# Value matmuls of a sink-window attention as two column tiles of 64 queries

## The chip, the cores and the metric

The kernel runs on one core of one Trainium2 chip. The metric is the device time of one execution in microseconds (us). Every difference is against the kernel before the change.

## What is computed

Attention with 2 batches, 8 heads, 768 positions and 64 values per head, in which a query sees the last 128 positions and the first 4 (the sinks). Two networks follow on the 1536 x 512 result: one with a rational function between its products, one with a squared ReLU.

```python
scores = scale * np.matmul(q, k.transpose(0, 1, 3, 2))
keep = (pos[None, :] < 4) | ((rel >= 0) & (rel < 128))
a = np.exp(np.where(keep, scores, -1e9) - max)        # max over the row
attn = np.matmul(a / (a.sum(-1) + 1e-9), v)           # 2 x 8 x 768 x 64
h = x @ w_in; P = a0 + a1*h + a2*h**2 + a3*h**3
x = (P / (1 + |b0|*|h| + |b1|*h**2 + 1e-6)) @ w_out   # 512 -> 2048 -> 512
h = np.maximum(x @ w_in2, 0); out = (h * h) @ w_out2
```

## The kernel before

The attention runs over 12 query blocks of 128 positions (6 per batch), and in each over four pairs of heads. A step of this loop is a *slot*; the 48 pairs give slots 0 to 47, and seven more finish the pipeline (`SLOTS`). In slot s TensorE computes the scores of pair s, transposes the weights of pair s - 3 (`turn_p`), and multiplies those of pair s - 4 with the values (`weigh_values`). VectorE adds the mask and finds the maximum, ScalarE takes the exponential and copies the transposed weights from PSUM to `pt_sb`. The order on each engine is written out by hand, and semaphores tie the engines together.

A block sees its own and the previous key block, so a pair has two slots of keys (`slots`), except in blocks 0 and 6, the first of each batch, which have one. The third block of a batch and those after it (`FAR`, eight in all) don't hold the sinks in their window: their sink weights are gathered in `p_cat` (ScalarE and VectorE), transposed (`turn_sinks`), copied to `pst_sb` by ScalarE, and multiplied with the sinks' values (`weigh_sinks`), all heads of a bank in one matmul. Columns 64 and 65 of the values hold ones, so that column 64 of a head's output is the softmax's sum; `normalise` (VectorE) divides by it. `turn_x` transposes the normalised block, and ScalarE and VectorE split it into `x_hi` and `x_lo` for the networks.

A value matmul holds the transposed weights of 128 queries as its stationary operand (f32) and streams 65 columns of its own head and 65 of the next head's, which go to spare columns of the bank and are never read (`own_and_spare`; a ninth head of zeros follows the eighth). Four heads share one PSUM bank; two banks alternate (`O_BANK`, `O_RING`).

The scores use f32r operands, each split in a high and a low part: three products. They hold the two heads of a pair in the two halves of the array's rows. GpSimd makes the splits: of keys and queries of block i (`split_k`, `split_q`), and between the blocks, of the weights of the networks (`split_weights`), 19 tiles in the loop in the order of `W_ORDER`. The SP queue issues all loads: keys and queries of block i, values of block i - 1 (behind a wait on `pv_done`), then weight tiles into a ring of four (`RAWS`, behind waits on `w_lo`). `up` and `down1_tile` are the products of the first network; the first four `up` lie between the last slots, and from there the networks fill the rest of the span.

Of the kernel before, what the change touches and what calls it, by code (L numbers as in the profile page):

```python
# [20 lines left out]
def sink_attention_two_mlps(nc: bass.Bass, n_sink, q_f, k_f, v_t, v_sink, w_in_1, w_out_1,  # L21
# [11 lines left out]
    HEADS = 2 * PAIRS  # L33
    NT = NB // BATCH
    SEQ = NT * BLK
    D = v_t.shape[2] // HEADS
    VD = D + 2
# [22 lines left out]
    with ctx:  # L60
        def sb(name, shape, dt=f32, scope=ctx):
            return scope.enter_context(nc.sbuf_tensor(name, shape, dt))
# [19 lines left out]
        q_hi = sb("q_hi", [128, QB, PAIRS, BLK], f32r, scope=att)  # L82
        q_lo = sb("q_lo", [128, QB, PAIRS, BLK], f32r, scope=att)
        k_hi = sb("k_hi", [128, KB, PAIRS, SEG], f32r, scope=att)
        v_sb = sb("v_sb", [128, KB, HEADS + 1, VD], scope=att)

        vs_raw = sb("vs_raw", [3 * SR, BATCH, VD], scope=att)
        own_head = sb("own_head", [3 * SR, HEADS], scope=att)
# [176 lines left out]
        @block.sync  # L265
        def _(sp):
            def load_qk(i):
                if i == LOADS:
                    sp.wait_ge(first_split, 4)
                elif i > LOADS:  # L270
                    sp.wait_ge(k_split, i - LOADS)
                sp.dma_start(k_raw[:, i % LOADS], k_f[i]).then_inc(k_in[i % LOADS], 16)
                if i > LOADS:
                    sp.wait_ge(q_split, i - LOADS)
                sp.dma_start(q_raw[:, i % LOADS], q_f[i]).then_inc(q_in[i % LOADS], 16)

            def load_v(i):
                b, t = divmod(i, NT)
                if i >= KB - 1:
                    sp.wait_ge(pv_done, PAIRS * (i - KB + 2))  # L280
                sp.dma_start(v_sb[:, i % KB, 0:HEADS, 0:D],
                             v_t[b, t * BLK:(t + 1) * BLK, :].rearrange("p (h d) -> p h d", d=D)).then_inc(v_in[i % KB], 16)

            def load_weights(m, f):
                n = w_tile(m, f)
                if n >= RAWS:
                    sp.wait_ge(w_lo, n - RAWS + 1)
                src = (w_in_1, w_out_1, w_in_2, w_out_2)[m]
                sp.dma_start(raw[:, n % RAWS], src[f, :, :]).then_inc(raw_in[n % RAWS], 16)

            for j in range(4):
                dst, src = ((k_raw, k_f), (q_raw, q_f))[j % 2]
                sp.dma_start(dst[:, 0, HALVES[j // 2]], src[0, :, HALVES[j // 2]]).then_inc(first_in[j], 16)  # L293
            load_qk(1)
            load_v(0)
            for part in range(3):
                sp.dma_start(vs_raw[part * SR:(part + 1) * SR, :, 0:D], v_sink.rearrange("b p d -> p b d")).then_inc(vs_in, 16)
            load_v(1)
            sp.dma_start(coef[:, 0:4], coef_a.partition_broadcast(128)).then_inc(coef_in, 16)
            sp.dma_start(coef[:, 4:6], coef_b.partition_broadcast(128)).then_inc(coef_in, 16)  # L300
            n = 0
            for i in range(2, NB):
                load_qk(i)
                if i > 2:
                    load_v(i - 1)
                while n < min(FT + FREE, 2 * (i - 1)):
                    load_weights(*W_ORDER[n])
                    n += 1
            load_v(NB - 1)
            for m, f in W_ORDER[n:]:  # L310
                load_weights(m, f)

            for n in range(NC * 4):
                sp.wait_ge(o_copied[n % 4], n // 4 + 1)
                sp.dma_start(out[n * 128:(n + 1) * 128, :], out_tile(n)).then_inc(stored[n % 4], 16)
            for j in range(4):
                sp.wait_ge(stored[j], 16 * NC)
# [3 lines left out]
        def _(pool):  # L321
# [95 lines left out]
            for i in range(2, NB):  # L417
                split_k(i)
                split_q(i)
                while w < min(FT + FREE, 2 * (i - 1)):  # L420
                    split_weights(*W_ORDER[w])
                    w += 1
            for m, f in W_ORDER[w:]:
# [4 lines left out]
        def _(pe):  # L428
# [44 lines left out]
                        last = nc.tensor.transpose(ps[:, bank, c:c + BLK], p_sb[:, i % PB, 2 * g + a, j, 0:BLK], ident[:])  # L473
                last.then_inc(p_turned, 1)

            flat = ps[:].rearrange("p b c -> p (b c)")

            def weigh_values(p):
                i, g = divmod(p, PAIRS)
                half = p // 2  # L480
                bank = O_BANK + half % O_RING
                slots = window(i)[1]
                pe.wait_ge(pt_ready, p + 1)
                if g == 0:
                    pe.wait_ge(v_in[i % KB], 16 * (i // KB + 1))
                    if i == 0:
                        pe.wait_ge(zeros_ready, 1)
                if half >= O_RING and p % 2 == 0:
                    pe.wait_ge(xn_ready, half - O_RING + 1)
                for a in range(2):  # L490
                    h = 2 * g + a
                    c = (h % 4) * VD
                    for j, slot in enumerate(slots):
                        end = i not in FAR and h % 4 == 3 and j == len(slots) - 1

                        own_and_spare = flat[:, bank * CH + c:bank * CH + c + 2 * (4 * VD - c)].rearrange("p (j k) -> p j k", j=2)[:, :, 0:D + 1]
                        last = nc.tensor.matmul(own_and_spare, pt_sb[:, p % 2, a, j, :], v_sb[:, slot, h:h + 2, 0:D + 1],  # L497
                                                start=(h % 4 == 0 and j == 0), stop=end, skip_group_check=True)
                last.then_inc(pv_done, 1)

            def turn_sinks(k):
# [7 lines left out]
            def weigh_sinks(k):  # L509
                pe.wait_ge(pst_ready, k + 1)  # L510
                if k == 0:
                    pe.wait_ge(vs_split, 1)
                i = FAR[k]
                for u in range(2):
                    bank = O_BANK + (2 * i + u) % O_RING
                    nc.tensor.matmul(ps[:, bank, 0:4 * VD], pst_sb[:],  # L516
                                     vs_sb[:, i // NT, 4 * u:4 * u + 4, :].rearrange("p h d -> p (h d)"),
                                     start=False, stop=True, skip_group_check=True).then_inc(o_done, 1)

            def turn_x(i):  # L520
                pe.wait_ge(xn_ready, 2 * (i + 1))
# [86 lines left out]
            for s in range(SLOTS):  # L608
# [4 lines left out]
                    keep_busy(5, O_BANK)  # L613
                if 3 <= s < PAIRS_ALL + 3:
                    turn_p(s - 3)
                if 4 <= s < PAIRS_ALL + 4:
                    weigh_values(s - 4)
                if s in X_SLOTS:
                    turn_x(X_SLOTS.index(s))
                if g == 2 and i - 1 in FAR:  # L620
                    turn_sinks(FAR.index(i - 1))
                if g == 3 and i - 1 in FAR:
                    weigh_sinks(FAR.index(i - 1))
                if s in FIRST_UPS:
                    up(0, FIRST_UPS.index(s))

# [178 lines left out]
        def _(dve):  # L805

            nc.vector.memset(fl(idle[:]), 0.0).then_inc(idle_ready, 1)
            nc.vector.memset(v_sb[:, :, :, D:VD], 1.0)
            nc.vector.memset(v_sb[:, :, HEADS, 0:D], 0.0)
            nc.vector.memset(q_one[:], Q_ONE).then_inc(zeros_ready, 1)  # L810

            for j in range(4):
# [5 lines left out]
            def normalise(half):  # L818
# [3 lines left out]
                dn = den[:, 4 * u:4 * u + 4]  # L822
                if i in FAR:
                    dve.wait_ge(o_done, 2 * FAR.index(i) + u + 1)
                else:
                    dve.wait_ge(pv_done, 2 * (half + 1))
                nc.vector.tensor_scalar(dn, o[:, :, D], 1e-9, None, ALU.add).then_inc(den_step, 1)
                dve.wait_ge(den_step, 2 * half + 1)
                nc.vector.reciprocal(dn, dn).then_inc(den_step, 1)
# [192 lines left out]
```

## Time and profile before

| | |
|---|---|
| time, median of 3 runs | 646.59 us (646.58 to 647.2) |
| the profiled execution's own time | 643.8 us |
| its span, first to last instruction | 642.1 us |
| TensorE busy | 633.6 us (99%) |
| VectorE, ScalarE, GpSimd busy | 386.2, 325.4, 177.0 us |

The profile is of one execution. Matmuls overlap in the array and their ends are modelled, so a TensorE that reads busy isn't one at its peak; the distance from one start to the next tells more. PE stands for TensorE's matmuls, PEld for its weight loads, DVE for VectorE, ACT for ScalarE, POOL for GpSimd, and L497 is line 497 of the kernel.

### The profile page before, as it was taken

What the parts mean: (1) busy time and instruction counts of PE and PEld (TensorE: products, weight loads), DVE (VectorE), ACT (ScalarE), POOL (GpSimd) and SP (SyncE); (2) the same over time, 40 slices, a digit from 0 to 9 for tenths busy, and PEclk for the clock granted to TensorE, in tenths of its full rate; (3) what the DMA queues carried; (4) which work ended last, traced back from release to release, by engine and by line L of the source; (5) the groups of instructions that cost most, each with busy time, mean ns of one, the idle gap of its engine ahead of it and who ended that gap; (6) DMA issues with size and microseconds to landing.
All of it is one profiled execution on the core that took longest, in us unless ns stands there. A gap on an engine that the chain in (4) does not pass through costs nothing.

```text
span 642.1 us, 8757 instructions
## 1 busy us (share of the span) xinstructions
PE 633.6 (99%) x3230; PEld 527.4 (82%) x3230; DVE 386.2 (60%) x744; ACT 325.4 (51%) x592; POOL 177.0 (28%) x190
## 2 busy tenths in 40 slices
PE   9899998999999999999999999999999999999997
PEld 7788887888888888888888888888888888888886
DVE  4656654799997999887999856444332222222222
ACT  5776775688875777666777632222222222222212
POOL 8999971122300000000000468885200000000000
PEclk9999999999999999999999999999999999999999
DMA  7444533021110000000000123331010000010001
GB/s 202 130 147 140 169 112 100 4 63 50 51 33 1 0 2 1 1 1 0 2 0 2 49 69 97 98 99 50 1 65 1 1 0 1 0 67 0 2 0 66
DMA packets 27739, 30.08 MB, mean 47 GB/s; under 512 B 14640, under 2 KB 15152, under 8 KB 27696
## 3 DMA queue, kind: packets, MB, share of 16 engines
q1 hardware_dynamic: 27696, 29.52, 15.0%
q8 instruction: 26, 0.43, 0.3%
q14 instruction: 17, 0.14, 0.1%
HBM read 26.36 MB, written 3.15 MB: 46 GB/s over the span
## 4 chain that ended last, share of the span: by engine, by line
PE 95%; POOL 2%; DVE 2%; DMA 1%; issue 0%; ACT 0%; SPq 0%; POOLq 0%
PE ps L557 40%; PE ps L575 20%; PE ps L597 20%; PE ps L497 6%; PE ps L473 3%; PE ps L448 3%; PE ps L524 1%; DMA k_raw<-in_k_f_dram 1%; POOL q_lo L368 1%; POOL k_lo L359 0%; POOL vs_f L385 0%; DVE x_lo L910 0%; DVE xn L833 0%; SPq L293 0%; PE ps L516 0%
## 5 line engine op out<-in xcount | busy, mean ns | idle before, releaser
L557 PE MATMUL ps<-x_hi,wi_hi 128*128 128x512 f32 x384 | 150.1, 391 | 0.0
L557 PE MATMUL ps<-x_hi,wi_lo 128*128 128x512 f32 x384 | 150.0, 391 | 0.0
L557 PE MATMUL ps<-x_lo,wi_hi 128*128 128x512 f32 x384 | 149.4, 389 | 0.0
L953 DVE TENSOR_TENSOR g_lo<-pv,g_hi 128x512 fp32r<-128x512 f32 x48 | 36.3, 757 | 172.1 <-ACT g_hi L780 172.1
L780 ACT ACTIVATE g_hi<-pv 128x512 fp32r<-128x512 f32 x48 | 30.4, 633 | 198.3 <-PE ps L597 190.4
L575 PE MATMUL ps<-g_hi,wo 128*128 128x512 f32 x384 | 126.7, 391 | 0.0
L597 PE MATMUL ps<-wo,g_hi 128*128 128x512 f32 x384 | 126.0, 390 | 0.0
L557 PEld LDWEIGHTS ps<-x_lo,wi_hi 128*128 128x128 f32 x384 | 72.5, 189 | 15.3
L575 PEld LDWEIGHTS ps<-g_hi,wo 128*128 128x128 f32 x384 | 72.1, 188 | 15.6 <-issue 0.7
L557 PEld LDWEIGHTS ps<-x_hi,wi_lo 128*128 128x128 f32 x384 | 72.1, 188 | 15.1
L597 PEld LDWEIGHTS ps<-wo,g_hi 128*128 128x128 f32 x384 | 72.1, 188 | 15.0
L557 PEld LDWEIGHTS ps<-x_hi,wi_hi 128*128 128x128 f32 x384 | 72.1, 188 | 14.8
L575 PE MATMUL ps<-g_lo,wo 128*128 128x512 f32 x192 | 74.7, 389 | 0.0
L597 PE MATMUL ps<-wo,g_lo 128*128 128x512 f32 x192 | 74.7, 389 | 0.0
L412 POOL TENSOR_SCALAR wi_hi<-raw 128x512 fp32r<-128x512 f32 x32 | 19.9, 622 | 192.5 <-PE ps L575 185.2
L852 DVE CUSTOM_DVE_ANT_0 p_sb<-ps,mask 128x264 f32<-128x264 f32 (+1 forms) x96 | 35.4, 406 | 36.8 <-PE ps L448 36.8
L414 POOL TENSOR_TENSOR wo<-raw,wo 128x512 fp32r<-128x512 f32 x32 | 43.0, 1344 | 41.2 <-DVE g_lo L928 39.5
L738 ACT ACTIVATE g_hi<-pv 128x512 fp32r<-128x512 f32 x48 | 30.4, 633 | 46.8 <-DVE pv L887 28.2
L497 PE MATMUL ps<-v_sb,pt_sb 128*128 128x130 f32 x352 | 47.6, 276 | 0.6 <-DVE xn L833 0.5
L414 POOL TENSOR_TENSOR wi_lo<-raw,wi_hi 128x512 fp32r<-128x512 f32 x32 | 47.0, 1469 | 2.7
L949 DVE TENSOR_TENSOR pv<-qs 128x512 f32<-128x512 f32 x48 | 47.2, 982 | 0.0
L497 PEld LDWEIGHTS ps<-v_sb,pt_sb 128*128 128x128 f32 x352 | 43.1, 191 | 1.5 <-issue 1.4
(81 smaller groups left out, 889.4 us busy)
## 6 DMA issues: line engine op xcount, KB each, us to landing
raw<-in_w_in_dram SPq DMA_DIRECT2D x32, 256.0 KB, 2.9
raw<-in_w_out_dram SPq DMA_DIRECT2D x32, 256.0 KB, 2.6
v_sb<-in_v_t_dram SPq DMA_DIRECT2D x12, 256.0 KB, 3.2
out_dram<-raw SPq DMA_DIRECT2D x12, 256.0 KB, 2.3
k_raw<-in_k_f_dram SPq DMA_DIRECT2D x11, 264.0 KB, 4.3
q_raw<-in_q_f_dram SPq DMA_DIRECT2D x11, 256.0 KB, 4.4
k_raw<-in_k_f_dram SPq DMA_DIRECT2D x2, 132.0 KB, 2.5
q_raw<-in_q_f_dram SPq DMA_DIRECT2D x2, 128.0 KB, 2.3
```

Source lines behind the costliest of these rows:

```text
L412: nc.gpsimd.tensor_scalar(hi, raw[:, n % RAWS, :], 1.0, 0.0, ALU.mult, ALU.add).then_inc(w_hi, 1)
L414: nc.gpsimd.tensor_tensor(lo, raw[:, n % RAWS, :], fl(hi), ALU.subtract).then_inc(w_lo, 1)
L448: last = nc.tensor.matmul(ps[:, bank, 0:len(slots) * cols].rearrange("p (j k) -> p j k", k=cols), qq[rows, i % QB, g, :], kk[rows, blocks, ...
L497: last = nc.tensor.matmul(own_and_spare, pt_sb[:, p % 2, a, j, :], v_sb[:, slot, h:h + 2, 0:D + 1], start=(h % 4 == 0 and j == 0), stop=en ...
L557: last = nc.tensor.matmul(ps[:, bank, :], wt[:, f, w], xt[:, d, t], start=(k == 0), stop=(k == 3 * KT - 1))
L575: last = nc.tensor.matmul(ps[:, j, :], wt[:, w], gt[:, n % 2, :], start=(f == 0 and k == 0), stop=(f == FT - 1 and k == 2))
L597: last = nc.tensor.matmul(ps[:, j, :], gt[:, n % 2, g], wt, start=(f == 0 and k == 0), stop=(f == FT - 1 and k == 2))
L738: nc.scalar.activation(g_hi[:, n % 2, :], pv[:, n % 2, :], ACT.Copy).then_inc(ghi_done, 1)
L780: nc.scalar.activation(g_hi[:, n % 2, :], pv[:, n % 2, :], ACT.Copy).then_inc(ghi2_done, 1)
L852: nc.vector.tensor_tensor_reduce(out=p_sb[:, i % PB, h].rearrange("p j k -> p (j k)")[:, 0:n], in0=ps[:, s_bank(2 * p + a), 0:n], in1=mask ...
L949: nc.vector.tensor_tensor(pv[:, n % 2, :], r, r, ALU.mult).then_inc(sq2_done, 1)
L953: nc.vector.tensor_tensor(g_lo[:, n % 2, :], pv[:, n % 2, :], fl(g_hi[:, n % 2, :]), ALU.subtract).then_inc(glo2_done, 1)
```

## The change

Each value matmul is written as two: one for queries 0 to 63, whose output goes to PSUM partitions 0 to 63, and one for queries 64 to 127. Each streams the 65 columns of its own head; the spare columns and the head of zeros go. In each slot `turn_x`, `turn_sinks` and `weigh_sinks` are issued ahead of `weigh_values`, so the sinks of a block are added before the values of its last pair, and `normalise` waits for both. In the loop over blocks the loads and splits of weights are thinned from two tiles a block to one and a half; four more tiles follow the loop.

```diff
-        v_sb = sb("v_sb", [128, KB, HEADS + 1, VD], scope=att)
+        v_sb = sb("v_sb", [128, KB, HEADS, VD], scope=att)
...
-                while n < min(FT + FREE, 2 * (i - 1)):
+                while n < min(FT + FREE, 3 * (i - 1) // 2):
                     load_weights(*W_ORDER[n])
...
-                while w < min(FT + FREE, 2 * (i - 1)):
+                while w < min(FT + FREE, 3 * (i - 1) // 2):
                     split_weights(*W_ORDER[w])
...
                     for j, slot in enumerate(slots):
-                        end = i not in FAR and h % 4 == 3 and j == len(slots) - 1
-
-                        own_and_spare = flat[:, bank * CH + c:bank * CH + c + 2 * (4 * VD - c)].rearrange("p (j k) -> p j k", j=2)[:, :, 0:D + 1]
-                        last = nc.tensor.matmul(own_and_spare, pt_sb[:, p % 2, a, j, :], v_sb[:, slot, h:h + 2, 0:D + 1],
-                                                start=(h % 4 == 0 and j == 0), stop=end, skip_group_check=True)
+                        end = h % 4 == 3 and j == len(slots) - 1
+                        for t in range(2):
+
+                            rows = slice(64 * t, 64 * (t + 1))
+                            last = nc.tensor.matmul(ps[rows, bank, c:c + D + 1], pt_sb[:, p % 2, a, j, rows], v_sb[:, slot, h, 0:D + 1],
+                                                    start=(h % 4 == 0 and j == 0), stop=end, skip_group_check=True)
                 last.then_inc(pv_done, 1)
...
# weigh_sinks
-                                     start=False, stop=True, skip_group_check=True).then_inc(o_done, 1)
+                                     start=False, stop=False, skip_group_check=True).then_inc(o_done, 1)
...
                     turn_p(s - 3)
-                if 4 <= s < PAIRS_ALL + 4:
-                    weigh_values(s - 4)
                 if s in X_SLOTS:
                     turn_x(X_SLOTS.index(s))
                 if g == 2 and i - 1 in FAR:
                     turn_sinks(FAR.index(i - 1))
                 if g == 3 and i - 1 in FAR:
                     weigh_sinks(FAR.index(i - 1))
+                if 4 <= s < PAIRS_ALL + 4:
+                    weigh_values(s - 4)
...
-            nc.vector.memset(v_sb[:, :, HEADS, 0:D], 0.0)
...
# normalise
                 if i in FAR:
                     dve.wait_ge(o_done, 2 * FAR.index(i) + u + 1)
-                else:
-                    dve.wait_ge(pv_done, 2 * (half + 1))
+                dve.wait_ge(pv_done, 2 * (half + 1))
```

## Rows read from the trace of the kernel before

**Rows 1.** The chain that ended last, shares of the span by line.
```profile
PE ps L557 40%; PE ps L575 20%; PE ps L597 20%; PE ps L497 6%; PE ps L473 3%; PE ps L448 3%; PE ps L524 1%; DMA k_raw<-in_k_f_dram 1%; POOL q_lo L368 1%; POOL k_lo L359 0%; POOL vs_f L385 0%; DVE x_lo L910 0%; DVE xn L833 0%; SPq L293 0%; P
```

**Rows 2.** TensorE's waits: us in total, times, longest us.
```profile
PE ps L448 <- POOL q_lo L368: 1.7, 1, 1.7
PE ps L473 <- DVE x_lo L910: 1.6, 1, 1.6
```

**Rows 3.** One window of the attention: busy us (instructions) of each engine, granted clock.
```profile
core 0: us, PE busy (x) PEld busy (x) DVE busy (x) ACT busy (x) POOL busy (x), PEclk, DMA share, GB/s
...
30.00:40.00 10.00, 10.00 (x92) 8.80 (x89) 6.71 (x29) 7.09 (x19) 9.58 (x11) 1.00 0.60 176
```

**Rows 4.** Groups of TensorE matmuls by shape: busy us, mean ns of one.
```profile
L557 PE MATMUL ps<-x_lo,wi_hi 128*128 128x512 f32 x384 | 149.4, 389 | 0.0
...
L497 PE MATMUL ps<-v_sb,pt_sb 128*128 128x130 f32 x352 | 47.6, 276 | 0.6 <-DVE xn L833 0.5
...
L448 PE MATMUL ps<-k_lo,q_hi 64*128 64x264 f32 x80 | 11.4, 279 | 0.0
```

**Rows 5.** Groups of weight loads by shape.
```profile
L497 PEld LDWEIGHTS ps<-v_sb,pt_sb 128*128 128x128 f32 x352 | 43.1, 191 | 1.5 <-issue 1.4
...
L473 PEld LDWEIGHTS ps<-ident,p_sb 128*128 128x128 f32 x176 | 18.6, 141 | 7.7 <-issue 1.8
...
L506 PEld LDWEIGHTS ps<-ident,p_cat 128*96 128x96 f32 x8 | 1.0, 126 | 0.0
```

**Rows 6.** Timeline of one slot: start, length covered, engine, line, how many.
```profile
27.47 0.39 PE L448 MATMUL ps<-k_hi,q_hi 64*128 64x264 f32 x2
...
27.81 0.28 PE L448 MATMUL ps<-k_lo,q_hi 64*128 64x264 f32 x2
28.02 0.42 PEld L473 LDWEIGHTS ps<-ident,p_sb 128*128 128x128 f32 x4
28.03 0.66 PE L473 MATMUL ps<-ident,p_sb 128*128 128x128 f32 x4
...
28.41 0.97 PEld L497 LDWEIGHTS ps<-v_sb,pt_sb 128*128 128x128 f32 x8
...
28.52 1.06 PE L497 MATMUL ps<-v_sb,pt_sb 128*128 128x130 f32 x8
...
29.51 0.19 PEld L448 LDWEIGHTS ps<-k_hi,q_hi 64*128 64x128 f32 x2
```

**Rows 7.** Timeline: GpSimd's splits, and the first scores of two blocks.
```profile
30.46 0.63 POOL L357 TENSOR_SCALAR k_hi<-k_raw 128x528 fp32r<-128x528 f32 x1
...
34.41 0.62 POOL L412 TENSOR_SCALAR wi_hi<-raw 128x512 fp32r<-128x512 f32 x1
...
36.42 0.39 PE L448 MATMUL ps<-k_hi,q_hi 64*128 64x264 f32 x2
...
38.31 0.64 POOL L357 TENSOR_SCALAR k_hi<-k_raw 128x528 fp32r<-128x528 f32 x1
...
45.38 0.39 PE L448 MATMUL ps<-k_hi,q_hi 64*128 64x264 f32 x2
...
103.89 0.62 POOL L412 TENSOR_SCALAR wo<-raw 128x512 fp32r<-128x512 f32 x1 [9.51 <-PE ps L448]
```

**Rows 8.** Timeline: ScalarE before the sinks of a block, and the values there.
```profile
42.26 0.91 ACT L655 ACTIVATE p_sb<-p_sb,nmax 128x264 f32<-128x264 f32 x2
...
43.10 0.60 ACT L713 ACTIVATE x_hi<-ps 128x512 fp32r<-128x512 f32 x1
...
43.59 0.27 ACT L721 ACTIVATE pst_sb<-ps 96x128 fp32r<-96x128 f32 x1
...
44.15 1.06 PE L497 MATMUL ps<-v_sb,pt_sb 128*128 128x130 f32 x8
```

**Rows 9.** Timeline: values of pair 44, idle time before them in brackets.
```profile
107.97 1.13 PE L497 MATMUL ps<-v_sb,pt_sb 128*128 128x130 f32 x8 [0.46 <-DVE xn L833]
```

**Rows 10.** The idle matmuls from 1 to 5.2 us, then from 8 to 9.8 us.
```profile
L431 PE MATMUL ps<-idle 128*128 128x256 f32 x18 | 4.2, 424 | 1.3 <-DVE idle L807 1.3
...
L431 PE MATMUL ps<-idle 128*128 128x256 f32 x10 | 1.7, 302 | 0.0
```

More of the change, by code:

```diff
@@ L474, in turn_p @@
                 last.then_inc(p_turned, 1)
-            flat = ps[:].rearrange("p b c -> p (b c)")
             def weigh_values(p):
```

## The prediction

> **What bounds the kernel now.** I read the chain of work that ended last, then the waits of TensorE, then windows, groups and the timeline of the stretch that the change touches. The chain runs through TensorE almost everywhere: 80% of the span in the two networks (L557, L575, L597), which the diff leaves alone, and 6%, 3% and 3% in the value matmuls (L497), the transpositions (L473) and the scores (L448) [rows 1]. TensorE's waits there are short: 1.7 us for the q_lo split and 1.6 us for x_lo in the whole execution [rows 2]. So between about 19 and 103 us the order in which TensorE issues sets the time, and whatever a pair of heads costs it goes straight into the end. GpSimd is close behind: 9.58 of 10 us busy from 30 to 40 us [rows 3]; the reader should see two engines near their limits there, and ask of a faster TensorE what GpSimd will do.
>
> One slot (one pair of heads) is read from the timeline [rows 6]. Its scores start at 27.47, the last of them at 27.81. The transpositions' first load comes at 28.02, the values' first load at 28.41 and first matmul at 28.52, the next slot's first score load at 29.51: a slot of 2.04. Eight value matmuls cover 1.06 us; less the 276 ns of the last one [rows 4], seven steps take 0.784, so one step is 0.112 us. There are 352 records for 176 written matmuls, so an f32 matmul runs as two passes, each with its own weight load.
>
> What a pass is made of. A load step is (0.97 - 0.191) / 7 = 0.111 us [rows 5, 6]. The columns: from 264 to 512 f32r columns a matmul grows from 279 to 389 ns [rows 4], 0.444 ns a column, which leaves a fixed 162 ns; a value pass of 130 f32 columns takes 276, so 114 ns for 130, 0.877 ns a column. Loads and columns run beside each other and are equally long, 0.111 and 0.114. This is why the 65 spare columns cost nothing today, and why taking them away alone would gain nothing: the load of 128 queries would still take 0.111.
>
> **The change part by part.** *The value matmuls.* Each becomes two, with 64 stationary columns and 65 moving ones: 704 passes for 352. Columns: 65 x 0.877 = 0.057 us. The load of 64 columns isn't in the trace. Bounds: 0.111 if a load doesn't shrink, 0.056 if it goes with the columns. Loads do shrink: the 96-column load takes 126 ns, the 128-column one 141 [rows 5]. I take 0.056, so a pass is 0.057 either way.
>
> Whether the two halves run at once decides the sign. The nearest rows are the scores, whose two heads sit in two halves of the array's rows: both loads of a step lie within one load's 0.19 us, both matmuls within one's 0.39 [rows 6]. Two tiles there load and compute together, and the second tile's load goes ahead of the first one's waiting matmul. I take the same for column halves, though the order here is less kind: both passes of one half come before those of the other, so the second half runs one pass behind. A pair with two key blocks then takes 8 x 0.057 + 0.057 = 0.513 us in place of 8 x 0.112 = 0.896: 0.383 less. One after the other it would be 16 x 0.057 = 0.912.
>
> The Trainium skill speaks against overlap: "TensorE: Matmul & The Clock Gate", Part 3, The mechanism, says that a weight load overlaps matmuls in flight only when the row group differs, and both halves use all rows. The trace disagrees with it in that form, since value loads at 0.111 and value columns at 0.114 on the same rows already fit in 0.112 a step. What the rule would make of the time is the fourth rival below, 685 in place of 638.
>
> *A new change of tiling.* Between the transpositions and the values there is none today: the values' first load starts with the last transposition (28.03 + 0.66 - 0.28 = 28.41). Where the array's split changes, the next load waits: 0.21 us from the last scores to the transpositions, and 29.51 - (28.52 + 1.06 - 0.276) = 0.21 from values to scores [rows 6]. The second stays. The first is new in every slot if a column split counts as such a change, and nothing is paid if it doesn't. On the path: the first value matmul would come 0.21 + 0.056 after the last transposition's start, where it now comes 0.11 after: 0.155 us dearer. I take 0.155, by the nearest rows; zero stays as the good end.
>
> The Trainium skill, "TensorEngine Tiling (Array Packing)", Key Properties, says that changing the mode, not just the tile, drains TensorE, and it lists 128x64 as a mode of its own. By it the sum keeps the 0.155; without it the gain would be about 6 us larger.
>
> Sum for a pair with two key blocks: -0.383 + 0.155 = -0.228, a slot of 1.81 in place of 2.04. For a pair with one (blocks 0 and 6): 5 x 0.057 + 0.155 = 0.44 for 4 x 0.112 = 0.45, nothing. Values of pairs 0 to 3 run ahead of the 1.7 us wait for q_lo, which absorbs them. Pairs 4 to 43 hold 36 of the first kind: 36 x 0.228 = 8.2 us. The last four pairs go from values straight back to transpositions or `up`, so they pay the change twice: 4 x (0.383 - 0.31) = 0.3.
>
> *The moved transpositions and sinks.* Moving `turn_x`, `turn_sinks` and `weigh_sinks` ahead of the values keeps all 128-wide work together, so they add no further change of tiling; their own passes stay. What they wait for comes due sooner. `weigh_sinks` waits for ScalarE's `pst_sb`, and the values and the next scores queue behind it. Now the values of such a slot start at 44.15 [rows 8]; the sinks take that place, 0.23 earlier by the shorter slot before: 43.92. `pst_sb` ends at 43.59 + 0.27 = 43.86, and doesn't come sooner, because x_hi ahead of it starts as the Exp pair ends (42.26 + 0.91 = 43.17), not at the transposition. Margin 0.06 us, eight times: between 0 and about 0.3 each; I take 0.05, in all 0.4. In exchange the normalisation gets its sinks earlier, so the 0.46 us that the values wait for xn at 107.97 [rows 9] go: -0.5.
>
> *The added wait on `pv_done`* in VectorE's `normalise`: until now `o_done` stood for it, because the sinks came behind the values. Now the values come last, where the sinks ended, so nothing is later than before; behind the wait stand the masks of the next slot. Cost zero. Without that cover it would be the value block that follows the sinks, 0.5 us, at eight places.
>
> *Thinner weight splits.* GpSimd takes 7.85 us for a block (30.46 to 38.31): 3.95 for k and q and 1.95 for each of two weight tiles [rows 7]. TensorE takes 8.96 (36.42 to 45.38), four slots of 2.04 and 0.80 for x and sinks; after the change 4 x 1.81 + 0.80 = 8.0. Unthinned, GpSimd would be 0.2 us a block from becoming the bound; with 1.5 tiles it takes 6.9. The four tiles put off cost 4 x 1.95 = 7.8 us of GpSimd after the loop, where it sits idle for 9.5 us before 103.89 [rows 7]; their loads stand behind the last value load in SP's queue and are first needed by products behind the attention. Zero. If that idle time shrinks with the attention, the wait falls on `up` tile 15 and on the first down product, both over 10 us later. The SP order is otherwise the same, its waits on `pv_done` come sooner. The smaller `v_sb` and the dropped memset lie in the start-up, ahead of the wait for q_lo; the `stop` flags issue nothing.
>
> Sum: 8.2 + 0.3 + 0.5 - 0.4 = 8.6 us. The profiled execution took 643.8 us (span 642.1 and 1.7 outside), so it would become 635.2; carried to the median of 646.6, which lies 2.8 above it, **638.0**.
>
> **The rivals.** *The halves run one after the other* (slower). Place: the values; price per pair of two blocks 16 x 0.057 + 0.155 - 0.896 = +0.17, x 36 = 6.2; one-block pairs 4 x 0.163 = 0.7; the last four 4 x 0.33 = 1.3; less 0.5: +7.7, 654.3. It decides once the 16 passes take over 0.74 us, 13 passes' worth. For it: passes of one half stand together in the order. Against: the scores.
> *A half overlap, or the gain eaten.* Twelve passes' worth: 36 x 0.06 = 2 us gained, 644.5. Or `weigh_sinks` waits 0.3 at eight places and ScalarE's copies come late: 642 to 646. For it: the 0.06 margin; against: ScalarE was busy 7.09 of 10 us [rows 3].
> *Nothing shrinks* (the change doesn't do what it says): loads of 64 columns take 0.111; overlapped, 9 x 0.112 + 0.155 - 0.896 = +0.27 a pair, +10, 657.
> *Loads don't run beside matmuls of the same rows*: each pass 0.056 + 0.057, 16 of them 1.81, with the change of tiling +1.07 a pair, x 36 = 38: 685. The value steps of today speak against it. The Trainium skill's row-group rule ("TensorE: Matmul & The Clock Gate", Part 3, The mechanism) is this rival.
> *The clock falls.* The granted clock reads 1.00 (2.4 GHz) with TensorE busy for 10.00 of 10 us [rows 3]. Before its rise, the back-to-back idle matmuls of the start took 424 ns each, later ones of the same shape 302 [rows 10]. At the lower level (1.2 GHz) the 84 us between 19 and 103 would take about 118 by that ratio: 680. Nothing in the trace points to a fall.
>
> **How the numbers follow.** About 0.2% (1.3 us) is what a measurement of this kernel can tell from no change. Overlap as forecast 0.70; half or eaten 0.12; one after the other, with loads that don't shrink, 0.15; row rule or clock 0.03. The first alone runs from 633 (no drain at the new change of tiling, part of it lost to the 0.06 margin) to 642. Adding the second, to 648, holds eight in ten, so the range is 633 to 648. Faster: 0.70 + 0.06 = 0.76. Same: 0.05 of the second and 0.01 of the third, 0.06. Slower: 0.18.
>
> **What would show it.** The values' group should show 704 records with loads well under 191 ns and a pair's 16 passes within 0.8 us, first start to modelled end; 0.2 us between the last transposition and the first value load; slots of 1.8 us; GpSimd idle in each block. I am wrong if the two halves' matmuls start 0.057 or more apart all along (serial), if the value group's step stays at 0.11, if TensorE waits on `pst_sb`, or if the granted clock leaves 1.00.

## The result, and the profile after

The change makes the kernel faster: 637.44 us (median of 4, 636.64 to 637.95) against 646.59 (median of 4, 643.81 to 647.2), a ratio of 0.9868 [0.9845, 0.989]. 638.0 was forecast, in a range of 633 to 648. The profiled execution took 637.39 us, its span 635.7; before, 643.8 and 642.1. So the profiles differ by 6.4 us and the medians by 9.15, and neither is the 8.6 of the sum. Both distances have to be explained.

The value matmuls first. The chain of work that ended last, by line (the networks are now L556, L574 and L596, the values L496):

```profile
PE ps L556 41%; PE ps L574 21%; PE ps L596 21%; PE ps L496 4%; PE ps L473 4%; PE ps L448 4%; PE ps L523 1%; DMA k_raw<-in_k_f_dram 1%; POOL k_lo L359 0%; PE ps L515 0%; POOL q_lo L368 0%; POOL q_hi L366 0%; POOL vs_f L385 0%; SPq L293 0%; P
```

The values' share fell from 6% to 4% [rows 1]. Their two groups, matmuls and loads (mean ns of one):

```profile
L496 PE MATMUL ps<-v_sb,pt_sb 128*64 128x65 f32 x704 | 31.7, 232 | 0.2 <-DVE xn L830 0.2
...
L496 PEld LDWEIGHTS ps<-v_sb,pt_sb 128*64 128x64 f32 x704 | 25.1, 140 | 8.5 <-issue 6.9 <-ACT pt_sb L662 0.4
```

704 records, and a load of 140 ns for 191 [rows 5]. One slot of the timeline, the counterpart of [rows 6]:

```profile
27.90 0.39 PE L448 MATMUL ps<-k_hi,q_hi 64*128 64x264 f32 x2
...
28.45 0.66 PE L473 MATMUL ps<-ident,p_sb 128*128 128x128 f32 x4
...
29.04 0.55 PEld L496 LDWEIGHTS ps<-v_sb,pt_sb 128*64 128x64 f32 x16 [0.17 <-issue]
29.04 0.69 PE L496 MATMUL ps<-v_sb,pt_sb 128*64 128x65 f32 x16
...
29.66 0.19 PEld L448 LDWEIGHTS ps<-k_hi,q_hi 64*128 64x128 f32 x2
```

Sixteen loads cover 0.55 us; less the last one's 0.140, eight pairs of halves take 7 steps of 0.0586. Two halves go through in the time forecast for one: they overlap from the first pass on. The slot is 1.76 us long (27.90 to 29.66) where it was 2.04.

Now what took some of it back. TensorE's waits, counterpart of [rows 2]:

```profile
PE ps L448 <- POOL q_lo L368: 3.1, 1, 3.1
PE ps L473 <- DVE x_lo L907: 1.6, 1, 1.6
...
PE ps L523 <- ACT pt_sb L662: 0.8, 1, 0.8
...
PE ps L496 <- DVE xn L830: 0.2, 1, 0.2
```

The wait for q_lo at the start of block 2 grew from 1.7 to 3.1 us, a wait of 0.8 on `pt_sb` is new, and the wait for xn fell from 0.46 [rows 9] to 0.2. Windows around the q_lo wait and in the middle, the last to be held against [rows 3]; then the kernel before, behind its own wait for q_lo:

```profile
core 0: us, PE busy (x) PEld busy (x) DVE busy (x) ACT busy (x) POOL busy (x), PEclk, DMA share, GB/s
15.50:19.70 4.20, 1.15 (x16) 0.74 (x12) 3.42 (x8) 2.85 (x7) 4.12 (x4) 0.86 0.40 106
19.70:25.60 5.90, 5.81 (x52) 4.59 (x52) 2.26 (x11) 2.04 (x5) 5.65 (x7) 0.52 0.42 148
...
30.00:40.00 10.00, 10.00 (x144) 7.91 (x140) 6.60 (x32) 8.16 (x21) 8.63 (x10) 1.00 0.44 126
```

```profile
18.80:25.00 6.20, 6.12 (x55) 5.49 (x56) 3.48 (x16) 3.89 (x9) 5.95 (x7) 1.00 0.64 207
```

TensorE is busy 1.15 of 4.20 us. The granted clock, 0.86 in that stretch, begins to fall there, and after it is 0.52, about its lower level of 1.2 GHz, for 5.9 us, though TensorE is then busy for 5.81 of them. In the kernel before it stayed at 1.00. In the timeline the slots there are 3.07 and 2.84 us long, and the shapes that took 0.69 take 1.14:

```profile
19.79 0.59 PE L448 MATMUL ps<-k_hi,q_hi 64*128 64x264 f32 x2 [3.14 <-POOL q_lo L368]
...
21.79 1.14 PE L496 MATMUL ps<-v_sb,pt_sb 128*64 128x65 f32 x16
22.86 0.59 PE L448 MATMUL ps<-k_hi,q_hi 64*128 64x264 f32 x2
...
25.70 0.39 PE L448 MATMUL ps<-k_hi,q_hi 64*128 64x264 f32 x2
```

And near the end of the attention, the new wait:

```profile
95.54 0.60 ACT L662 ACTIVATE pt_sb<-ps 128x512 f32<-128x512 f32 x1 [0.36 <-PE ps L473]
...
96.28 0.63 PE L523 MATMUL ps<-ident,xn 128*128 128x128 f32 x4 [0.78 <-ACT pt_sb L662]
...
97.56 0.39 PE L448 MATMUL ps<-k_hi,q_hi 64*128 64x264 f32 x2
```

The starts of scores divide the 6.4 us between the profiles. In the kernel before, block 2 and the last block's fourth pair start here:

```profile
18.88 0.39 PE L448 MATMUL ps<-k_hi,q_hi 64*128 64x264 f32 x2 [1.71 <-POOL q_lo L368]
...
103.09 0.39 PE L448 MATMUL ps<-k_hi,q_hi 64*128 64x264 f32 x2
```

The scores of block 2 start 0.91 later (18.88 before, 19.79 now). Those of block 3 start at 29.66 instead of 27.47 [rows 6], so another 1.28 was lost in four slots that should have gained about 1.1: the low clock cost some 2.4 us there. The last block's fourth pair starts at 97.56 instead of 103.09: 7.72 gained in the 35 slots between, with the new wait of 0.78 in them. The rest gains 0.87. Together: -0.91 - 1.28 + 7.72 + 0.87 = 6.4.

### The profile page after: what moved, and what is told of

Read it like the earlier page. It is cut to its first block, busy times and chain, and to the rows that moved or that the text cites. A ratio compares the mean times of both kernels' runs of the same rounds, so it can differ in the third digit from the quotient of the medians.

```text
span 635.7 us, 9476 instructions
## 1 busy us (share of the span) xinstructions
PE 624.6 (98%) x3582; PEld 512.6 (81%) x3582; DVE 384.5 (60%) x743; ACT 325.4 (51%) x592; POOL 177.5 (28%) x190
## 4 chain that ended last, share of the span: by engine, by line
PE 96%; POOL 2%; DMA 1%; DVE 1%; issue 0%; SPq 0%; ACT 0%; POOLq 0%
PE ps L556 41%; PE ps L574 21%; PE ps L596 21%; PE ps L496 4%; PE ps L473 4%; PE ps L448 4%; PE ps L523 1%; DMA k_raw<-in_k_f_dram 1%; POOL k_lo L359 0%; PE ps L515 0%; POOL q_lo L368 0%; POOL q_hi L366 0%; POOL vs_f L385 0%; SPq L293 0%; POOL k_hi L357 0%
## 5 line engine op out<-in xcount | busy, mean ns | idle before, releaser
L556 PE MATMUL ps<-x_hi,wi_hi 128*128 128x512 f32 x384 | 150.2, 391 | 0.0
L556 PE MATMUL ps<-x_hi,wi_lo 128*128 128x512 f32 x384 | 150.1, 391 | 0.0
L556 PE MATMUL ps<-x_lo,wi_hi 128*128 128x512 f32 x384 | 149.4, 389 | 0.0
L574 PE MATMUL ps<-g_hi,wo 128*128 128x512 f32 x384 | 126.8, 391 | 0.0
L596 PE MATMUL ps<-wo,g_hi 128*128 128x512 f32 x384 | 125.9, 390 | 0.0
L556 PEld LDWEIGHTS ps<-x_lo,wi_hi 128*128 128x128 f32 x384 | 72.5, 189 | 15.4
L574 PEld LDWEIGHTS ps<-g_hi,wo 128*128 128x128 f32 x384 | 72.1, 188 | 15.7 <-issue 0.7
L556 PEld LDWEIGHTS ps<-x_hi,wi_lo 128*128 128x128 f32 x384 | 72.1, 188 | 15.1
L556 PEld LDWEIGHTS ps<-x_hi,wi_hi 128*128 128x128 f32 x384 | 72.1, 188 | 15.0
L596 PEld LDWEIGHTS ps<-wo,g_hi 128*128 128x128 f32 x384 | 72.1, 188 | 14.9
L574 PE MATMUL ps<-g_lo,wo 128*128 128x512 f32 x192 | 74.7, 389 | 0.0
L596 PE MATMUL ps<-wo,g_lo 128*128 128x512 f32 x192 | 74.7, 389 | 0.0
L654 ACT ACTIVATE p_sb<-p_sb,nmax 128x264 f32<-128x264 f32 (+1 forms) x96 | 41.9, 487 | 2.9 <-DVE nmax L849 2.9
L596 PEld LDWEIGHTS ps<-wo,g_lo 128*128 128x128 f32 x192 | 36.2, 189 | 7.8
```

The source lines that it names most:

```text
L556: last = nc.tensor.matmul(ps[:, bank, :], wt[:, f, w], xt[:, d, t], start=(k == 0), stop=(k == 3 * KT - 1))
L574: last = nc.tensor.matmul(ps[:, j, :], wt[:, w], gt[:, n % 2, :], start=(f == 0 and k == 0), stop=(f == FT - 1 and k == 2))
L596: last = nc.tensor.matmul(ps[:, j, :], gt[:, n % 2, g], wt, start=(f == 0 and k == 0), stop=(f == FT - 1 and k == 2))
L654: nc.scalar.activation(row, row, ACT.Exp, bias=nmax[:, i % PB, h:h + 1], scale=-1.0).then_inc(p_ready, 1)
```

## The experiments

### Do the halves overlap, and what sets the step?

**One part undone: the kernel before without its spare columns.** 128 queries and 65 columns.

```diff
-  last = nc.tensor.matmul(own_and_spare, pt_sb[:, p % 2, a, j, :], v_sb[:, slot, h:h + 2, 0:D + 1],
+  last = nc.tensor.matmul(ps[:, bank, c:c + D + 1], pt_sb[:, p % 2, a, j, :], v_sb[:, slot, h, 0:D + 1],
```

> The kernel before without its spare columns: value matmuls of 128 queries and 65 columns, one tile, all else as before. If the weight load of 128 queries sets the step (0.111 us), the step stays at 0.11 and the time within 1.5 us of the kernel before. If the streamed columns set it, the step falls to about 0.06, 8 passes take 0.45 us less a pair, and the time falls by some 18 us. If the spare columns hold the clock up, the granted clock drops in the attention and the time grows by tens of us.

Measured: 649.48 and 651.81 us at a mean granted clock of 0.987 and 0.984, ratio 1.0079 [1.0053, 1.0106]; 673.05 and 674.26 at 0.949 and 0.947, which the ratio leaves out (662.43 is the median of the four). A slot in the timeline of the execution of 651.81, then two windows (columns as above):

```profile
42.99 0.39 PE L448 MATMUL ps<-k_hi,q_hi 64*128 64x264 f32 x2
...
44.05 1.00 PE L496 MATMUL ps<-v_sb,pt_sb 128*128 128x65 f32 x8
44.98 0.39 PE L448 MATMUL ps<-k_hi,q_hi 64*128 64x264 f32 x2
```

```profile
19.60:33.40 13.80, 13.77 (x70) 12.28 (x71) 4.16 (x20) 4.87 (x11) 12.01 (x14) 0.51 0.21 71
...
112.00:119.00 7.00, 7.00 (x31) 6.45 (x31) 1.62 (x7) 2.04 (x5) 0.00 (x0) 0.52 0.15 37
```

At full clock the slot is 1.99 us, 0.05 less than before: half the columns, the same load, nearly the same step. From the first scores of block 3 (34.17) to the last block's fourth pair (108.41), all at a granted clock of 1.00, it is 74.24 us, where the kernel before takes 75.62. So the load of 128 queries did set the step, as the prediction read it. The time went the other way, because after the wait for q_lo, here 2.9 us, the clock stayed at 0.51 for 13.8 us, with a TensorE that reads busy for 13.77 of them; it did so again later, 0.52 from 112 to 119 us with TensorE busy throughout. The spare columns were hardly a loss in the step, and with them the profile of before has no such stretch. Whether the columns or the shorter wait (1.7) kept the clock up, this run doesn't separate.

**Halves with the spare columns back**, 64 queries and 130 columns.

```diff
-  last = nc.tensor.matmul(ps[rows, bank, c:c + D + 1], pt_sb[:, p % 2, a, j, rows], v_sb[:, slot, h, 0:D + 1],
+  own_and_spare = ps[:].rearrange("p b c -> p (b c)")[rows, bank * CH + c:bank * CH + c + 2 * (4 * VD - c)].rearrange("p (j k) -> p j k", j=2)[:, :, 0:D + 1]
+  last = nc.tensor.matmul(own_and_spare, pt_sb[:, p % 2, a, j, rows], v_sb[:, slot, h:h + 2, 0:D + 1],
```

> The changed kernel with the spare columns put back: two column tiles of 64 queries, 130 columns each. If columns and loads both set the step, it goes from 0.0585 to about 0.114 us for two halves, a pair of two blocks costs 8 x 0.056 = 0.45 us more, 40 of them 18 us and the one-block pairs 1.8: about 657 us. If the half load alone had brought the gain, the step stays and the time is that of the changed kernel, 637.

Measured: 651.25 us, 1.0093 [1.0073, 1.0113], granted clock 1.000 in the profile, through a wait for q_lo of 2.1 us.

```profile
37.41 0.39 PE L448 MATMUL ps<-k_hi,q_hi 64*128 64x264 f32 x2
...
38.56 1.11 PE L497 MATMUL ps<-v_sb,pt_sb 128*64 128x130 f32 x16
39.60 0.39 PE L448 MATMUL ps<-k_hi,q_hi 64*128 64x264 f32 x2
```

Slots of 2.19 us, 0.43 longer than in the changed kernel. Over eight steps that is 0.054 each, so two halves step by 0.0586 + 0.054 = 0.112: twice the columns, nearly twice the step. In the changed kernel, then, the columns and the loads have to shrink together, and both did. Of the 20 us expected over the changed kernel, 14 came: from block 3 to the last block's fourth pair this kernel takes 80.72 us (27.88 to 108.60) for 67.90 (29.66 to 97.56), but it comes to block 3 1.8 us sooner, as its clock didn't fall and its block 2 started at 18.70 for 19.79.

**One half after the other**: the loop over halves moved outermost, so that eight passes of one half stand ahead of eight of the other.

```diff
-                for a in range(2):
...
-                        for t in range(2):
+                for t in range(2):
+                    rows = slice(64 * t, 64 * (t + 1))
+                    for a in range(2):
```

> The changed kernel with the loop over the two halves outermost: all passes of queries 0 to 63 of a pair, then all of 64 to 127. If the halves overlap because their passes alternate in the order of issue, the 8 passes of a half now stand together, a pair takes about 16 x 0.057 = 0.9 us in place of 0.47, a slot about 2.2, and the time is about 16 us above the changed kernel, 653, slower than before. If TensorE finds the other half's loads and matmuls wherever they stand in its queue, slots stay at 1.76 and the time at 637.

Measured: 647.07 us, 1.0018 [1.0001, 1.0035].

```profile
38.52 0.39 PE L448 MATMUL ps<-k_hi,q_hi 64*128 64x264 f32 x2
...
39.67 0.97 PE L495 MATMUL ps<-v_sb,pt_sb 128*64 128x65 f32 x16
40.56 0.39 PE L448 MATMUL ps<-k_hi,q_hi 64*128 64x264 f32 x2
```

The sixteen passes take 0.97 - 0.23 = 0.74 us, 13 steps of 0.057, and the slot is 2.04 again. Neither branch of the expectation had that: fully in turn would be 16 steps, full overlap 8. Some three passes of each half still run together. The overlap is real, and it reaches only a few instructions ahead; the changed kernel has it all because its halves alternate.

### The clock after the wait for q_lo

**Twenty idle matmuls ahead of the scores of block 2**, placed behind their wait for VectorE's mask.

```diff
+                if 2 * p + 1 >= S_RING:
+                    pe.wait_ge(masked, 2 * p + 2 - S_RING)
+                if i == 2 and g == 0:
+                    keep_busy(20, s_bank(2 * p))
                 if i > 0 and g == 0:
...
-                if 2 * p + 1 >= S_RING:
-                    pe.wait_ge(masked, 2 * p + 2 - S_RING)
```

> The changed kernel with 20 idle matmuls of 256 columns ahead of the wait for the splits of block 2, written to the bank that the next scores overwrite. If slots 8 and 9 (3.07 and 2.84 us) are long because the granted clock fell to 0.50 after the 3.1 us wait, the clock stays at 1.00, these slots take about 1.8 each, and the time falls by about 2.3 us to 635. If something else makes them long, such as the loads or splits of block 3, nothing changes or the idle matmuls delay the scores.

Measured: 637.91 us (635.58 to 641.48), 0.9883 [0.9857, 0.9909]. A miss, and the timeline says why:

```profile
18.09 4.11 PE L431 MATMUL ps<-idle 128*128 128x256 f32 x20 [1.72 <-DVE nmax L851]
...
22.13 0.39 PE L450 MATMUL ps<-k_hi,q_hi 64*128 64x264 f32 x2
```

They waited for the mask themselves, started at 18.09, ran at a granted clock of 0.59 (0.2 us each) and held block 2 back to 22.13.

**Sixteen of them one step sooner**, at the start of slot 8 in a bank that is free.

```diff
+                if s == 2 * PAIRS:
+                    keep_busy(16, t_bank("p", s - 3))
```

> The changed kernel with 16 idle matmuls ahead of the scores of block 2 in a bank that is free at that moment, so that they start as slot 7 ends and not behind a mask. They take 16 x 0.119 = 1.9 of the 3.1 us that TensorE waits there. If the clock falls because TensorE stands idle, it stays at 1.00 or falls more rarely, slots 8 and 9 take about 1.8 us, and the time is about 2.3 us below the changed kernel, 635. If idle matmuls don't count, the clock and the time are those of the changed kernel.

Measured: 634.89 us (634.03 to 636.08), 0.9831 [0.9804, 0.9858].

```profile
16.30 2.17 PE L431 MATMUL ps<-idle 128*128 128x256 f32 x16
...
19.40 0.39 PE L448 MATMUL ps<-k_hi,q_hi 64*128 64x264 f32 x2 [0.93 <-issue]
...
21.16 0.39 PE L448 MATMUL ps<-k_hi,q_hi 64*128 64x264 f32 x2
```

The same scores start at about the same time (19.40, was 19.79), and the two slots from there take 1.76 and 1.77 us (the next starts at 22.93) instead of 3.07 and 2.84. So the fall of the clock was a cost of its own, 2.4 us in these slots and 2.5 between the medians, more than the 0.91 by which block 2 had started later. In the profiled execution (636.08, mean clock 0.997) the clock fell later on, to 0.50 from 97.9 to 101.3 us, behind the wait of 1.58 us for x_lo that ends at 96.99. In the changed kernel the wait for x_lo was as long (1.59), and the clock read 1.00 from 100 to 110 us. The executions at 0.999 to 1.000 took 634.03 to 634.89.

**The wait itself shortened**: GpSimd makes the mask of the heads before the splits of block 1.

```diff
-            split_k(1)
-            split_q(1)
             nc.gpsimd.memset(vs_raw[:, :, D:VD], 1.0).then_inc(vs_ready, 1)
...
             pool.wait_ge(vs_ready, n)
+            split_k(1)
+            split_q(1)
```

> The changed kernel with GpSimd's preparation of the head mask for the sinks ahead of the splits of block 1, where GpSimd waits for the load. The splits of block 2 should end up to 1.5 us sooner, TensorE's wait for q_lo shrink from 3.1 to about 1.6 us, and the clock fall less often: 1.5 to 4 us below the changed kernel. If the loads of block 2 are late instead, nothing changes; if the splits of block 1 come late, slot 4 waits and the gain is lost.

Measured: 634.35 us (633.8 to 636.81), 0.9838 [0.9815, 0.9861].

```profile
15.72 1.27 POOL L368 TENSOR_TENSOR q_lo<-q_raw,q_hi 128x512 fp32r<-128x512 f32 x1
15.77 2.33 DVE L913 TENSOR_TENSOR vs_sb<-vs_f,vs_sb 32x1056 fp32r<-32x1056 f32 x1 [0.46 <-ACT vs_sb L723]
...
18.72 0.39 PE L448 MATMUL ps<-k_hi,q_hi 64*128 64x264 f32 x2 [1.96 <-DVE nmax L849]
```

q_lo now ends at 17.0 and nobody waits for it. The next in line shows: VectorE's split of the sinks' values, 2.33 us long, which holds back the mask on which the scores wait. One wait hid another. In this profiled execution (636.81) the clock fell here too, behind a wait of 2.0 us (columns as above):

```profile
20.00:26.00 6.00, 6.00 (x74) 4.82 (x74) 2.63 (x15) 3.85 (x9) 5.75 (x7) 0.72 0.42 135
```

The three executions at 1.000 took 633.8 to 634.35.

### The order and the thinning

**Values ahead of x and sinks again**, all else as changed.

```diff
+                if 4 <= s < PAIRS_ALL + 4:
+                    weigh_values(s - 4)
                 if s in X_SLOTS:
...
-                if 4 <= s < PAIRS_ALL + 4:
-                    weigh_values(s - 4)
```

> The changed kernel with the old order in the slot: values ahead of the x transpositions, the sinks' transposition and the sinks. If every change between 64-column and 128-wide work costs 0.2 us, some 11 slots with x and 8 with sinks pay one more, 19 x 0.2 = 3.9 us, less the 0.8 us wait of the x transposition for the copy of the transposed weights, which values would cover again: about 3 us above the changed kernel, 640.5. If the order doesn't matter, it is at most 0.8 us faster than the changed kernel.

Measured: 638.5 us (636.51 to 639.25), 0.9888 [0.9866, 0.991]; the interval overlaps that of the change. The slots tell it better:

```profile
32.38 0.39 PE L448 MATMUL ps<-k_hi,q_hi 64*128 64x264 f32 x2
...
34.84 0.39 PE L448 MATMUL ps<-k_hi,q_hi 64*128 64x264 f32 x2
```

And the same slot in the changed kernel:

```profile
33.23 0.39 PE L448 MATMUL ps<-k_hi,q_hi 64*128 64x264 f32 x2
...
35.53 0.39 PE L448 MATMUL ps<-k_hi,q_hi 64*128 64x264 f32 x2
```

A slot that turns x and the sinks takes 2.46 us for 2.30, one that weighs sinks 2.20 for 2.10: the second change of tiling costs 0.10 to 0.16 there. But the wait on `pt_sb` falls from 0.8 to 0.2. From the first scores of block 3 to the last block's fourth pair, at a granted clock of 1.00 in both, it is 69.02 us (28.81 to 97.83) for 67.90. So the order is worth about 1.1 us, less than expected, and the total alone wouldn't show it.

**Two weight tiles a block again**: `2 * (i - 1)` for `3 * (i - 1) // 2`, in the loads and the splits.

> The changed kernel with two weight tiles split per block again. GpSimd then needs 7.85 us for a block, and TensorE takes 7.94 for one (35.53 to 43.47), so by my sum nothing is lost: within 0.5 us of the changed kernel, GpSimd without gaps. The rival is that GpSimd becomes the bound, with TensorE waiting for q_lo at the start of blocks: 2 us or more slower than the changed kernel.

Measured: 638.61 us (636.9 to 638.95), 0.9892 [0.9873, 0.9912].

A block takes 7.97 us (35.94 to 43.91); in the changed kernel it takes 7.94 (35.53 to 43.47). No block after block 2 waits for q_lo. From the first scores of block 3 to the last block's fourth pair it is 68.35 us (29.87 to 98.22) for 67.90, at a granted clock of 1.00 in both. So the thinning is worth about 0.45 us in the blocks. The 1.2 us in the total go with a mean clock of 0.991 to 0.992 in four of the six executions (0.994 to 0.995 in the changed kernel), and in the profile with a granted clock of 0.57 from 20 to 28 us. Whether GpSimd's splits have a part in that longer fall stays open.

### The new wait, and everything together

**The last-but-one x back in the wide ring.** `turn_x` of the last blocks goes to a bank of a late ring of two, where the transposed weights copied by `pt_sb` still lie. Without values between the two, TensorE comes to that bank sooner than ScalarE's copy.

```diff
- ... or kind == "x" and k < NB - 3 or ...
+ ... or kind == "x" and k < NB - 2 or ...
```

> The changed kernel with one more x transposition (block 9) in the ring of three PSUM banks. If the 0.78 us wait of that transposition comes from sharing one of two late banks with the weights transposed just before it, the wait goes; and the 1.6 us wait of the next weights' transposition for x_lo goes too if nothing else is late: 0.8 to 2.4 us below the changed kernel. If other work is late right behind (x_lo, the normalisation), only part of it shows.

Measured: 634.45 us (633.98 to 636.2), 0.9837 [0.9814, 0.9861]: 3.0 less than the change.

```profile
PE ps L448 <- POOL q_lo L368: 3.0, 1, 3.0
PE ps L431 <- DVE idle L806: 1.3, 1, 1.3
PE ps L448 <- issue: 0.4, 1, 0.4
...
```

In this list, longest first, both the wait on `pt_sb` (0.8) and the later one for x_lo (1.6) are gone. The second was there before the change too, so this is in part an improvement on both kernels.

**All of it**: heads first, the wide ring, and VectorE's split of the sinks' values in two halves, in slots 10 and 14.

```diff
-                if k == 0:
-                    pe.wait_ge(vs_split, 1)
+                if k == 0 or FAR[k] // NT > FAR[k - 1] // NT:
+                    pe.wait_ge(vs_split, FAR[k] // NT + 1)
...
-                if s == 6:
+                if s in (10, 14):
+                    b = (s - 10) // 4
...
-                    nc.vector.tensor_tensor(vs_sb[rows], vs_f[rows], fl(vs_sb[rows]), ALU.subtract).then_inc(vs_split, 1)
+                    nc.vector.tensor_tensor(vs_sb[rows, b], vs_f[rows, b], fl(vs_sb[rows, b]), ALU.subtract).then_inc(vs_split, 1)
```

> The changed kernel with three waits removed: the head mask ahead of the splits of block 1; VectorE's split of the sink values in two halves in slots 10 and 14 instead of in one piece in slot 6; the x transposition of block 9 in three banks. Block 2 should start at about 17 us instead of 19.8, with hardly a wait, so the clock should stay at 1.00: 2.8 + 2.4 + 2.4 (bank waits) = some 6 to 7 us below the changed kernel, 630 to 632. If the clock falls without the wait, or the splits in slots 10 and 14 hold up the masks, it is 634 as with either edit alone.

Measured: **630.69 us** (630.46 to 631.17), 0.9768 [0.9742, 0.9793]; granted clock 0.999 to 1.000 in all six executions. TensorE's waits, longest first (the 1.3 stands at the start of the program), and the first scores of block 2 and of the last block's fourth pair:

```profile
PE ps L431 <- DVE idle L806: 1.3, 1, 1.3
PE ps L448 <- issue: 0.7, 2, 0.5
...
```

```profile
17.26 0.39 PE L448 MATMUL ps<-k_hi,q_hi 64*128 64x264 f32 x2 [0.46 <-issue]
...
92.03 0.39 PE L448 MATMUL ps<-k_hi,q_hi 64*128 64x264 f32 x2
```

**The same with six idle matmuls** at the start of slot 8, in case a short gap there still lowers the clock.

> As e12_early_block2, with 6 idle matmuls (0.7 us) ahead of block 2. If e12 has no wait left there, they only delay block 2: 0.7 us above e12. If a wait is left and the clock falls in it, they save 1 to 2 us.

Measured: 630.64 us (630.45 to 631.01), 0.9766 [0.9741, 0.9792]. No difference: nothing of the clock is left to gain. The delay of 0.7 us expected in that case didn't come either: TensorE stands idle there for 0.46 us anyway, and in the profile block 2 starts at 17.56 for 17.26.

**The kernel before with the same three edits**, value matmuls of 128 queries and all the rest as before.

> The kernel before (value matmuls of 128 queries, spare columns, old order) with the same three waits removed as in e12_early_block2. If the tiling of the values is worth 0.27 us a slot, as the slots of both traces say (2.04 and 1.76), then 36 pairs and the tail put this kernel about 10 to 11 us above e12, at 641. If the change lived from the waits and the clock that surround it, the distance is 8 us or less.

Measured: 640.89 us (640.82 to 641.03), 0.9919 [0.9906, 0.9933], clock 0.999 to 1.000.

```profile
17.30 0.39 PE L448 MATMUL ps<-k_hi,q_hi 64*128 64x264 f32 x2 [0.19 <-issue]
...
101.80 0.40 PE L448 MATMUL ps<-k_hi,q_hi 64*128 64x264 f32 x2
```

This pair of kernels is the clean comparison: full clock in both, the same start (17.26 and 17.30), no long wait in either. The change is worth 640.89 - 630.69 = 10.2 us. Of it 9.73 lie between these two rows and those of the kernel above (84.50 against 74.77 us from the start of slot 8 to that of slot 47), and about 0.5 behind them. The two were measured on different chips, where the kernel before had medians of 646.18 and 645.65 us, so some 0.5 of the 10.2 could be the chips'; the 9.73 is read within one execution of each.

## Why the prediction was right, point by point

**Overlap of the halves, and the sign**: right. The step of 0.057 us forecast for a pass is 0.0586 for a pair of halves. The rival of halves one after the other has its own point, "once the 16 passes take over 0.74 us": the reordered kernel sat on that point with 0.74, and at full clock came out where the kernel before does (644.0 and 644.67 against 643.2 to 644.6). So the line between gain and loss was drawn in the right place.

**The one-pass lag**: this is the term of the sum that was mis-sized. I had the second half run one pass behind, 0.513 us for a pair with two key blocks. The halves start together: 8 x 0.0586 = 0.469, and with the 0.155 of the new change of tiling a plain slot gains 0.27 instead of 0.228. Measured: 0.28 (2.04 to 1.76). With one key block I had nothing; 8 passes in four steps give 0.06, and in the clean pair of kernels the plain one of these slots gains that (1.38 to 1.31). The four together gain 0.45 (6.59 to 6.14), more than half of it in slot 28, for which no cause is claimed. The 9.73 us of that pair, less these 0.45, is 0.265 for each of the 35 slots with two key blocks, since the slots that weigh sinks gain less (2.28 to 2.10).

**The new change of tiling**: right. From the last transposition's start (28.45 + 0.66 - 0.28 = 28.83, with the length that the prediction took for one) to the first value load (29.04) it is 0.21 us, as forecast. The Trainium skill's rule that a new mode drains TensorE ("TensorEngine Tiling (Array Packing)", Key Properties) agrees with these 0.2 us. The Trainium skill's row-group rule ("TensorE: Matmul & The Clock Gate", Part 3, The mechanism), by which the sixteen passes would follow each other, loads and columns apart, doesn't agree with sixteen passes in 0.47 us.

**xn, sinks, thinning**: the wait for xn lost 0.26 of its 0.46. `weigh_sinks` never waited for `pst_sb`, so the 0.4 set aside wasn't spent; the margin was thin (in slot 19 `pst_sb` ends at 44.47 and the sinks' load starts at 44.52), but held. The thinner splits cost nothing, and GpSimd went from 9.58 busy of 10 us [rows 3] to 8.63. It isn't idle in each block, as forecast: it waits 2.68 us for a weight tile before 43.02, and then has no gap up to 56.9.

**What the sum lacked.** "Nothing in the trace points to a fall" held for the execution that was read and misled about the changed kernel, and the size of that rival was wrong. The clock left 1.00, which the prediction had named as a sign of being wrong. Rows 2 had the 1.7 us wait for q_lo, ahead of the stretch that the change speeds up. It grew by 1.4: by 0.5 because TensorE comes to it sooner, after the four faster pairs that the prediction saw ("which absorbs them"), and by 0.9 because block 2 starts later. The prediction took the wait for harmless. With it the clock fell: not for the rival's 84 us, but for about 6, which cost 2.4. The start of block 2 varied between 18.7 and 19.8 us among the kernels that add or move nothing ahead of it, so no cause of it is claimed. The 0.8 us on `pt_sb` came from the moved `turn_x`: I asked what the moved steps wait for and looked at `pst_sb` only, not at the PSUM bank that they write.

**The 2.8 us between the profiled execution and the median of before**, carried along unexplained, go with the clock as well. Executions of the kernel before with a mean clock of 1.000 took 643.2 to 644.6 us, those at 0.995 to 0.997 between 645 and 647.6. The profiled one was of the first sort; most were of the second. With the waits of the start and the end taken out, all six took 640.8 to 641.0 at 0.999 to 1.000. I carried the sum from a profile with no fall to a median with one, and the changed kernel had its fall in every execution (0.994 to 0.995). That these falls lie at the waits is shown for the kernels with a trace; in the undisturbed profile of before there is none to see, so for its other executions it is an inference from the kernel with the waits removed.

So 638.0 came close to 637.44 by errors that nearly cancel. Between the medians: a gain of 10.2 (forecast 8.6), less the later start, the low clock and the new wait, 0.9 + 2.4 + 0.8 = 4.1, which the sum hadn't, plus the 2.8 by which the median of before lay above its undisturbed profile, 8.9 in all; 9.15 was measured.

## What to carry to other kernels

A matmul whose weight load and columns take equally long, as here, gains only when both shrink. Cutting the stationary operand into two column tiles does that, if the two halves alternate in the order and work of one tiling stands together. Before a wait next to the edited stretch is costed at its length, look at the granted clock behind it; and compare two kernels at equal clock, or the difference of the medians mixes the edit with the clock. When a step moves ahead of another, list the waits on the buffer that it writes as well as on the data that it reads.

## What the runs showed of the hardware

- Two column halves on the same rows start their passes together: 0.0586 us for two of 64 queries and 65 columns, about 0.112 for two with 130 columns.
- That overlap reaches a few instructions ahead. With eight passes of one half ahead of eight of the other, they took 13 steps, not 8 and not 16.
- A TensorE that reads busy for 13.77 of 13.80 us can have a granted clock of 0.51. At the start of block 2 the clock stayed at 1.00 behind a wait of 2.1 us (halves with spare columns) and read 0.72 behind one of 2.0 (heads first), 0.57 behind 2.3 (two weight tiles) and 0.52 behind 3.1 (the changed kernel). Behind the wait of 1.6 us for x_lo it stayed at 1.00 in the changed kernel and read 0.50 with the sixteen idle matmuls. So the length of the wait alone doesn't tell.
- Six idle matmuls changed nothing in a kernel without a long wait (630.64 against 630.69); sixteen, in the place of a wait of 3.1 us, were worth 2.5.
